# Filling the hand-over from a streamed hidden layer to a routed one: rows moved into waits, a routing begun early, transposes taken per gather

## The chip, the core and the metric

One Trainium2 chip, one of its cores, one launch of the kernel. TensorE (PE) multiplies matrices and loads weights (PEld), VectorE (DVE) does elementwise work and reductions, ScalarE (ACT) activations and copies out of PSUM, GpSimd (POOL) the indirect transfers and one reduction over partitions, SyncE (SP) the plain transfers. The metric is the device time of one execution in microseconds (us), as the median of several runs.

## The reference, cut to what matters

```python
# 1. gated linear attention, state (48 x 48) per head, 768 steps
state = f[:, :, t, :, None] * state + einsum('bhd,bhe->bhde', k[:, :, t], v[:, :, t])
y[:, :, t] = einsum('bhd,bhde->bhe', q[:, :, t], state)
# 2. x (3072 x 384):  softplus layer
g = softplus(x @ w_in)          # 384 -> 2048
x2 = g @ w_out                  # 2048 -> 384
# 3. routing by capacity, then 8 experts
logits = x2 @ w_gate            # 3072 x 8
for idx in argsort(-logits.flatten()):      # largest first
    tok, e = idx // 8, idx % 8
    if assigned[tok] < 0 and counts[e] < 384: assigned[tok] = e; counts[e] += 1
out[mask_e] = relu(x2[mask_e] @ w1[e]) @ w2[e]     # 384 -> 1024 -> 384
```

Each expert gets exactly 384 tokens. Everything is float32.

## The kernel before, in words

**Streamed part.** The 3072 tokens are cut into 8 steps of 384. A step has 16 slots (`FT`), one for each 128 hidden features. In a slot PE multiplies three k-tiles of `wi` with the step's tokens (`hidden`, L1329), ACT makes absolute value, exponential and logarithm of it (L779 to L783), DVE joins these to softplus (`hidden` of DVE, L954), and two slots later PE multiplies the result with `wo` into three PSUM banks (`project`, L1344). The routing logits come with the same product, as eight further columns of `wo`. The attention for the coming steps is laid between these slots. The loop on every engine runs over `n` from `FIRST` to `LAST`; `LAST` is 128 + 2.

**The last step.** It keeps its 16 softplus tiles (`g_last`). Its loop forms only the logits, four softplus tiles at a time, in four column groups (`last_logits`, L1359); ACT copies the four partial sums out (L837), PE adds them (`sum_quarters`, L1368), ACT writes the logits of the last 384 tokens (L839). Then come the rows of x2: `last_rows(first, count)` (L1376) does `count` of 48 products (3 token tiles with 16 softplus tiles each); each product is two matmuls in the trace. `ROWS_FIRST` = 12 of them stand ahead of the first routing, the rest between its points by the list `ROWS_BESIDE`. Each finished token tile is copied by ACT (L844) and stored by SP to `x_rows` in device memory (L520).

**Routing.** There are eight routings, one for each expert, in the order in which experts fill. DVE works in a chain of small operations, each waiting for the one before by the semaphore `s_chain` (`link`). First it finds the largest magnitude of all logits (L1012 to L1014), POOL reduces it over partitions (L722), DVE makes a power of two of it and scales the logits to `key` (L1017 to L1019). A routing (`route`) then finds each token's best open expert (L1046 to L1052), and narrows the expert's threshold in five rounds: DVE compares all tokens with 63 cuts (`above`, L1067), PE counts per expert (24 matmuls, L1418), DVE sets `flag` (L1071), PE sums over experts (L1421), DVE takes the step (`junk`, `rise`, L1072, L1073) and forms the next cuts (L1061). After the rounds come counts (L1423), ties and own positions (L1427), and the list: DVE builds a one-hot table `onelow` (L1140), PE gathers the token numbers with it (L1434), ACT writes `idx` (L851). Each exchange with PE is a point: DVE raises `s_rd`, PE waits for it in `point(kn, j)`, and raises `s_rp`. There are 14 points in a routing, numbered from 0.

**Experts.** POOL gathers the 384 rows of the expert in three indirect transfers (`rows_in`, L730) after all rows were stored, all three on one semaphore, and its weights in two (L739). PE transposes the 3 x 3 tiles of 128 x 128 (kind "T", L1445), ACT copies one k-tile after the other into `xgT` (L856), PE does 24 products of the first layer (kind "U", L1455), ACT the ReLU (L861), PE 24 products of the second (kind "D", L1464, for the last expert L1476), ACT copies the result out of PSUM (`ysb`, L872), POOL scatters it. The order of the 57 products is the list `UP_DOWN`. While expert kn computes, PE also serves the routing of expert kn+1: `beside` calls `point(kn+1, j)` and then `BESIDE[j]` products, for j from 0. `BESIDE` begins 0, 11, so both points 0 and 1 stand ahead of the nine transposes. The transposes write the PSUM banks that hold the former expert's result, and wait for its copy with `s_y`.

Of the kernel before, what the change touches and what calls it, by code (L numbers as in the profile page):

```python
# [5 lines left out]
ALU = mybir.AluOpType  # L6
# [7 lines left out]
P = 128  # L14
# [62 lines left out]
BESIDE = [0, KT * ST + 2] + [1, 4] * (ROUNDS - 2) + [1, 5] + [3, 3, 8]  # L77
# [3 lines left out]
ROWS_FIRST = 12  # L81
ROWS_BESIDE = [1, 4] * (ROUNDS - 1) + [1, 5, 3, 3]
ROWS_BESIDE += [FT * TT - ROWS_FIRST - sum(ROWS_BESIDE), 0]
# [77 lines left out]
def build(nc, q, k, v, f, w_in, w_out, w_outT, w_gate, w1, w2, cst, lmask, out):  # L161
    with ExitStack() as ctx:
# [221 lines left out]
        s_rp = sem("s_rp")  # L384
        s_list = sem("s_list")
        s_star = sem("s_star")
        s_xg = [sem(f"s_xg{i}") for i in range(2)]
        s_w1 = [sem(f"s_w1{i}") for i in range(2)]
# [314 lines left out]
        def _(pool):  # L703
# [21 lines left out]
            def rows_in(kn, par):  # L725

                pool.wait_ge(s_list, kn + 1)
                pool.sem_inc(s_mark, 1)
                for m in range(ST):
                    nc.gpsimd.indirect_dma_start(  # L730
                        out=xg[:, par, m, :], out_offset=None, in_=x2_dram,
                        in_offset=bass.IndirectOffsetOnAxis(ap=idx[:, par, m:m + 1], axis=0)).then_inc(s_xg[par], 16)
# [149 lines left out]
        def _(dve):  # L882
# [90 lines left out]

            for n in range(FIRST, LAST):
                for u, i in WEIGH[n]:
                    weigh(dve, nc.vector, u, i)
                for part_, u in PIECES.get(n - 1, []):
                    if part_ == "KV":
                        scan_states(u)
                if n == PREP_LATE:  # L980
                    late_constants()
                for u, i in PREP[n]:
                    prep_v(dve, u, i)
                if n == GATE + 1:
                    dve.wait_ge(s_gate, 1)
                    nc.vector.tensor_copy(gateT, x2_ps[:, 0, :]).then_inc(s_gateT, 1)
                elif n == GATE + 3:
                    gate_columns()
                    quarter_sum()
                if 0 <= n < FT * STEPS:  # L990
                    hidden(n)
                for part_, u in PIECES[n]:
                    if part_ == "S":
                        scores(u)


            dve.wait_ge(s_x2ev, 2 * B - 1)
            dve.wait_ge(s_last, 2)
            dve.wait_ge(s_set, 5)
            steps_done = [0, 0]  # L1000

            def note(ins):

                ins.then_inc(s_chain, 1)
                steps_done[0] += 1

            def link(ins, kn=0):

                note(ins)
                dve.wait_ge(s_chain, kn * steps_done[1] + steps_done[0])  # L1010

            link(nc.vector.tensor_scalar(t3[:, :, :], logits[:, :, :], -1.0, None, ALU.mult))  # L1012
            link(nc.vector.tensor_tensor(t3[:, :, :], t3[:, :, :], logits[:, :, :], ALU.max))
            nc.vector.tensor_reduce(big[:, 0:1], t3[:, :, :], AX.XY, ALU.max).then_inc(s_big, 1)  # L1014
            dve.wait_ge(s_big, 2)
            bits = big_all[:, :].bitcast(I32)
            link(nc.vector.tensor_scalar(bits[:, 1:2], bits[:, 0:1], 0x7F800000, None, ALU.bitwise_and))  # L1017
            link(nc.vector.tensor_scalar(bits[:, 2:3], bits[:, 1:2], -1.0, float(254 << 23), ALU.mult, ALU.add))
            link(nc.vector.tensor_scalar(key[:, :, :], logits[:, :, :], big_all[:, 2:3], None, ALU.mult))  # L1019
            note(nc.vector.tensor_copy(ones_b[:, :], ones))  # L1020
            note(nc.vector.tensor_scalar(tokno[:, :], colno, part, -float(N // 2), ALU.add, ALU.add))
            note(nc.vector.tensor_scalar(nremT[:, 0:1], part[0:E, :], -1.0, float(E), ALU.mult, ALU.add))
            note(nc.vector.tensor_copy(nremT[:, 1:2], nrem[0:E, 0:1]))
            link(nc.vector.tensor_copy(upto_b[:, :], upto))
            before = steps_done[0]
# [6 lines left out]

            def route(kn, slot):
# [3 lines left out]
                def chain(ins):  # L1037
                    link(ins, kn)

                def ready(ins, point):  # L1040
                    ins.then_inc(s_rd, 1)
                    dve.wait_ge(s_rp, kn * POINTS + point + 1)

                V = nc.vector

                chain(V.tensor_tensor(t3[:, :, :], key[:, :, :], by_expert(pen[:, :]), ALU.add))  # L1046
                chain(V.tensor_reduce(top[:, :], t3[:, :, :], AX.X, ALU.max))
                note(V.tensor_tensor(weff[:, :], top[:, :], taken[:, :], ALU.subtract))
                chain(V.tensor_tensor(t3b[:, :, :], t3[:, :, :], by_token(top[:, :]), ALU.is_ge))
                chain(V.tensor_tensor(t3[:, :, :], t3b[:, :, :], by_expert(rev), ALU.mult))  # L1050
                chain(V.tensor_reduce(bstar[:, :], t3[:, :, :], AX.X, ALU.max))
                chain(V.tensor_tensor(best[:, :, :], by_expert(rev), by_token(bstar[:, :]), ALU.is_equal))  # L1052
# [84 lines left out]
                for m in range(ST):  # L1137
                    note(V.scalar_tensor_tensor(out=where[:, :, m], in0=high[:, :], scalar=float(m),
                                                in1=tokno[:, :], op0=ALU.is_equal, op1=ALU.mult))
                V.tensor_tensor(  # L1140
                    onelow, low[:, :].rearrange("p (c o) -> p c o", o=1).broadcast_to([P, NC, P]),
                    lowno.rearrange("p (o t) -> p o t", o=1).broadcast_to([P, NC, P]), ALU.is_equal).then_inc(s_rd, 1)
# [3 lines left out]
            steps_done[0], steps_done[1] = before, steps_done[0] - before  # L1146
            for pair in range(0, E // 2 - 1):
                for par in range(2):
                    steps_done[0] = before
                    route(pair * 2 + (1 + par), 1 - par)  # L1150
            steps_done[0] = before
            route(E - 1, 1)

        @block.tensor
        def _(pe):
# [226 lines left out]
            for n in range(FIRST, LAST):  # L1382
# [19 lines left out]
                elif n >= FT * (STEPS - 1) + 2:  # L1402
                    last_logits(n - 2)
# [6 lines left out]
            def point(kn, j):  # L1410

                pe.wait_ge(s_rd, kn * POINTS + j + 1)
# [17 lines left out]
                else:  # L1430
                    if not isinstance(kn, int) or kn:
                        pe.wait_ge(s_list, kn)
                    for c in range(NC):
                        last = nc.tensor.matmul(ring[:, 2, 288:288 + ST], onelow[:, c, :], where[:, c, :],  # L1434
# [3 lines left out]
            def product(kn, par, half, m):  # L1438

                kind, a, n = UP_DOWN[m]  # L1440
                if kind == "T":
                    if (a, n) == (0, 0):
                        pe.wait_ge(s_xg[par], (half + 1) * 48)
# [4 lines left out]
                elif kind == "U":  # L1448
                    if n == 0:
                        if a == 0:  # L1450
                            pe.wait_ge(s_xgT, (kn + 1) * KT)
                            pe.wait_ge(s_w1[par], (half + 1) * 16)
                        if a >= 2:
                            pe.wait_ge(s_hr, kn * FT2 + a - 1)
                    last = nc.tensor.matmul(h_ps[:, a % 2, 0:CAP], w1_sb[:, par, n, a * P:(a + 1) * P],  # L1455
# [24 lines left out]
            def beside(kn, par, pair, routed):  # L1480

                for j in range(POINTS):
                    point(routed, j)
                    done = sum(BESIDE[:j])
                    for m in range(done, done + BESIDE[j]):
                        product(kn, par, pair, m)

            sum_quarters()
            pe.wait_ge(s_last, 2)
            last_rows(0, ROWS_FIRST)  # L1490
            for j in range(POINTS):
                point(0, j)
                last_rows(ROWS_FIRST + sum(ROWS_BESIDE[:j]), ROWS_BESIDE[j])
# [45 lines left out]
```

## Time and profile before

| what | value |
|---|---|
| time, median of 3 runs | 1075.21 us (1073.79 to 1075.77) |
| profiled execution, its own time | 1073.82 us |
| its span in the trace | 1071.6 us |
| PE busy | 1001.7 us, 93% |
| DVE busy | 538.8 us, 50% |
| ACT busy | 457.5 us, 43% |
| POOL busy | 288.3 us, 27% |

The span is the time between the first and the last event of the trace; 2.2 us of the execution's own time lie around it. Busy time of PE counts matmuls whose ends are modelled, so a busy PE can still stand still for short stretches. The eight experts begin at about 732.9 us of the span; one of them takes 41.8 us in the steady state. The granted clock (PEclk) is the share of TensorE's full 2.4 GHz: 1.00 or 0.50, and between them where a row spans a change.

### The profile page before, as it was taken

The numbers are of one execution on the slowest core, as the hardware profiler recorded it, in microseconds if no ns is written. First come the engines' busy times: TensorE is split into PE (matmuls) and PEld (weight loads), VectorE is DVE, ScalarE is ACT, GpSimd is POOL, SyncE is SP. The second block draws the span as 40 slices with busy tenths as digits, with TensorE's granted clock in tenths as the row PEclk, the third lists the DMA queues.
The fourth block names the chain that finished last, engine by engine and source line by source line (L and its number), as shares of the span: only waits on it lengthen the run. The fifth ranks groups of instructions, "written<-read, shape, count | busy, mean of one in ns | idle before, by whom it ended". The sixth has DMA issues, their size and how long they took to land.

```text
span 1071.6 us, 23067 instructions
## 1 busy us (share of the span) xinstructions
PE 1001.7 (93%) x9390; PEld 601.7 (56%) x9390; DVE 538.8 (50%) x1283; ACT 457.5 (43%) x1074; POOL 288.3 (27%) x279
## 2 busy tenths in 40 slices
PE   4659999999999999999999999896999999999996
PEld 4635656556556556566565554454555555555553
DVE  3665445445445455455455322474665756756600
ACT  3446466666666666566566536201011111111120
POOL 1053233343343344343243200002113113022121
PEclk8669999999999999999999999996999999999998
DMA  6740121211211211211210100012304314214120
GB/s 202 238 128 23 42 57 30 64 44 29 65 43 30 65 43 29 67 41 29 69 39 13 34 7 23 8 71 85 140 24 162 125 38 162 105 59 147 67 110 22
DMA packets 51304, 74.44 MB, mean 69 GB/s; under 512 B 27008, under 2 KB 45568, under 8 KB 48768
## 3 DMA queue, kind: packets, MB, share of 16 engines
q1 hardware_dynamic: 45824, 38.37, 12.1%
q0 software_dynamic: 5376, 34.61, 8.8%
q8 instruction: 74, 1.21, 0.5%
q14 instruction: 30, 0.25, 0.1%
HBM read 58.80 MB, written 9.44 MB: 64 GB/s over the span
## 4 chain that ended last, share of the span: by engine, by line
PE 90%; ACT 4%; DVE 2%; issue 1%; DMA 1%; POOL 1%; SPq 0%; DVEq 0%; POOLq 0%; ACTq 0%
PE banks L1329 24%; PE banks L1344 22%; PE banks L1455 13%; PE banks L1464 10%; PE banks L1376 3%; PE banks L1256 3%; PE banks L1418 3%; PE banks L1276 2%; PE banks L1251 2%; PE banks L1476 1%; PE banks L1293 1%; PE banks L1234 1%; PE banks L1210 1%; ACT work L856 1%; PE banks L1221 1%
## 5 line engine op out<-in xcount | busy, mean ns | idle before, releaser
L1329 PE MATMUL banks<-xT,wi 128*128 128x384 f32 x768 | 275.6, 497 | 7.2 <-DMA xT<-work 6.1
L1344 PE MATMUL banks<-wo,g 128*128 128x392 f32 x672 | 245.4, 501 | 0.0
L670 POOL TENSOR_TENSOR work<-work 128x384 f32<-128x384 f32 x112 | 130.0, 1180 | 266.7 <-ACT work L595 251.3
L1329 PEld LDWEIGHTS banks<-xT,wi 128*128 128x128 f32 x768 | 141.2, 191 | 101.4 <-issue 7.8
L1344 PEld LDWEIGHTS banks<-wo,g 128*128 128x128 f32 x672 | 121.2, 190 | 74.0
L1455 PE MATMUL banks<-work 128*128 128x384 f32 x384 | 147.4, 510 | 5.4 <-ACT work L856 5.4
L779 ACT ACTIVATE sp<-banks 128x384 f32<-128x384 f32 x128 | 62.9, 491 | 209.2 <-PE banks L1329 209.2
L954 DVE SCALAR_TENSOR_TENSOR g<-banks,sp 128x384 f32<-128x384 f32 x112 | 62.1, 555 | 153.2 <-ACT sp L783 153.2
L1464 PE MATMUL banks<-work 128*128 128x384 f32 x336 | 119.8, 492 | 0.0
L676 POOL TENSOR_TENSOR work<-work 128x384 f32<-128x384 f32 x84 | 84.9, 1026 | 123.7 <-ACT work L602 123.7
L861 ACT ACTIVATE work<-banks 128x384 f32<-128x384 f32 x64 | 31.4, 491 | 201.0 <-PE banks L1455 201.0
L1455 PEld LDWEIGHTS banks<-work 128*128 128x128 f32 x384 | 67.9, 191 | 42.4 <-ACT work L856 7.5
L543 DVE TENSOR_TENSOR work<-work 128x384 f32<-128x384 f32 x140 | 84.7, 638 | 0.0
L1464 PEld LDWEIGHTS banks<-work 128*128 128x128 f32 x336 | 62.2, 190 | 39.4
L783 ACT ACTIVATE sp<-sp 128x384 f32<-128x384 f32 x128 | 66.9, 523 | 4.1
L781 ACT ACTIVATE sp<-sp 128x384 f32<-128x384 f32 x128 | 66.9, 523 | 4.0
L739 POOL DMA_INDIRECT work<-in_w,widx x16 | 16.8, 1051 | 188.0 <-DVE widx L1098 185.6
L566 DVE TENSOR_TENSOR_SCAN work<-chunkstart,work 128x384 f32<-128x384 f32 x28 | 27.6, 986 | 63.6 <-ACT work L644 63.5
L919 DVE TENSOR_TENSOR_SCAN work<-work 112x336 f32<-112x336 f32 x32 | 40.8, 1274 | 34.1 <-ACT work L812 34.0
L1067 DVE TENSOR_TENSOR work<-weff,cand 128x1512 bf16<-128x1512 f32 x32 | 55.2, 1724 | 0.0
L945 DVE COPY_PREDICATED work<-levmask,banks 128x96 f32<-128x96 uint32 x192 | 50.6, 264 | 6.6
L1071 DVE TENSOR_SCALAR flag<-banks,nremT 8x63 bf16<-8x63 f32 x40 | 10.9, 272 | 82.4 <-PE banks L1418 82.4
(166 smaller groups left out, 1072.3 us busy)
## 6 DMA issues: line engine op xcount, KB each, us to landing
work<-in_f SPq DMA_DIRECT2D x64, 72.0 KB, 2.1
work<-in_k SPq DMA_DIRECT2D x64, 72.0 KB, 2.1
work<-in_q SPq DMA_DIRECT2D x64, 72.0 KB, 2.0
work<-in_v SPq DMA_DIRECT2D x32, 144.0 KB, 2.2
x_rows<-x2s SPq DMA_DIRECT2D x7, 576.0 KB, 3.4
xT<-work SPq DMA_DIRECT2D x96, 36.0 KB, 1.9
wi<-in_w_in SPq DMA_DIRECT2D x2, 1536.0 KB, 7.1
work<-in_w_outT SPq DMA_DIRECT2D x1, 3072.0 KB, 15.2
```

Source lines behind the costliest of these rows:

```text
L543: nc.vector.tensor_tensor(by_group(diff[:, m % 3, :], n), view, view[:, :, ref:ref + 1].broadcast_to([P, TOK // n, n]), ALU.subtract).then ...
L670: ops.tensor_tensor(dst[rows, z, :], src[rows, s, :], expo[rows, (7 * u + e) % EXPO, :], ALU.mult).then_inc(done, 1)
L676: ops.tensor_tensor(lev[rows, z, j, :].rearrange(halves, h=2, n=n), halves_of(s, n)[rows], expo[rows, (7 * u + j + 3) % EXPO, :].rearrange ...
L779: nc.scalar.activation(sp[:, m, :], h_ps[:, m, 0:TOK], ACT.Abs).then_inc(s_abs, 1)
L781: nc.scalar.activation(sp[:, m, :], sp[:, m, :], ACT.Exp, scale=-1.0).then_inc(s_ex, 1)
L783: nc.scalar.activation(sp[:, m, :], sp[:, m, :], ACT.Ln, bias=1.0).then_inc(s_ln, 1)
L954: nc.vector.scalar_tensor_tensor(out=g_last[:, ft, :] if late else g[:, n % 4, :], in0=h_ps[:, n % 2, 0:TOK], scalar=0.0, in1=sp[:, n % 2, :],
L1067: ready(V.tensor_tensor(above, weff[:, :].rearrange("p (c o) -> p c o", o=1).broadcast_to([P, NC, TMAX]), tried.rearrange("p (o t) -> p o ...
L1329: last = nc.tensor.matmul(h_ps[:, n % 2, 0:TOK], wi[:, kk, ft * P:(ft + 1) * P], xT[:, t % 2, kk, :], start=(kk == 0), stop=(kk == KT - 1))
L1344: last = nc.tensor.matmul(x2_ps[:, m, 0:OW], g[:, n % 4, m * P:(m + 1) * P], wo[:, ft, :], start=(ft == 0), stop=(ft == FT - 1))
L1455: last = nc.tensor.matmul(h_ps[:, a % 2, 0:CAP], w1_sb[:, par, n, a * P:(a + 1) * P], xgT[:, n, :], start=(n == 0), stop=(n == KT - 1))
L1464: last = nc.tensor.matmul(x2_ps[:, n, 0:DM], hid[:, a, n * P:(n + 1) * P], w2_sb[:, par, a, :], start=(a == 0), stop=(a == FT2 - 1))
```

## The change

In four places:

1. PE does three of `last_rows` in the last slot ahead of the last group of `last_logits`, two more ahead of `sum_quarters`, and seven after it (before: twelve after it).
2. DVE does the constants and, for the logits of the first seven steps, the magnitude and the best expert of each token in the slots `LAST - 11`, `- 9`, `- 7` and `- 5`. After the last step's logits it does the same for their 24 columns alone, makes `weff` straight from `top`, and writes `key` behind the first `above`. The first routing starts with its round 0.
3. The first routing's `onelow` is written in two halves, and PE begins its list after the first.
4. The first expert's transposes go gather by gather, each gather with a semaphore of its own; for experts 1 to 6 the three transposes of the first k-tile stand between points 0 and 1; for every expert the first three products of the first layer each wait for their own k-tile of `xgT` (before: the first waited for all three).

```diff
-BESIDE = [0, KT * ST + 2] + [1, 4] * (ROUNDS - 2) + [1, 5] + [3, 3, 8]
+BESIDE = [ST, KT * ST - ST + 2] + [1, 4] * (ROUNDS - 2) + [1, 5] + [3, 3, 8]
-ROWS_FIRST = 12
+ROWS_FIRST = (3, 2, 7)
...
-                        in_offset=bass.IndirectOffsetOnAxis(ap=idx[:, par, m:m + 1], axis=0)).then_inc(s_xg[par], 16)
+                        in_offset=bass.IndirectOffsetOnAxis(ap=idx[:, par, m:m + 1], axis=0)
+                    ).then_inc(s_xg[par] if kn else s_xg_first[m], 16)
...
+            def best_of(cs):
+                V = nc.vector
+                link(V.tensor_reduce(top[:, cs], logits[:, cs, :], AX.X, ALU.max))
+                link(V.tensor_tensor(t3b[:, cs, :], logits[:, cs, :], of_token(top, cs), ALU.is_ge))
+                link(V.tensor_tensor(t3[:, cs, :], t3b[:, cs, :], of_expert(rev, cs), ALU.mult))
+            def first_of(cs):
+                V = nc.vector
+                link(V.tensor_reduce(bstar[:, cs], t3[:, cs, :], AX.X, ALU.max))
+                note(V.tensor_tensor(best[:, cs, :], of_expert(rev, cs), of_token(bstar, cs), ALU.is_equal))
+            def magnitude(cs, out):
+                link(nc.vector.scalar_tensor_tensor(out=t3[:, cs, :], in0=logits[:, cs, :], scalar=-1.0,
+                                                    in1=logits[:, cs, :], op0=ALU.mult, op1=ALU.max))
+                return nc.vector.tensor_reduce(out, t3[:, cs, :], AX.XY, ALU.max)
+            earlier, later = slice(0, NC - TT), slice(NC - TT, NC)
...
+                if n == LAST - 11:
+                    routing_constants()
+                elif n == LAST - 9:
+                    dve.wait_ge(s_x2ev, STEPS - 1)
+                    link(magnitude(earlier, big[:, 1:2]))
+                elif n == LAST - 7:
+                    best_of(earlier)
+                elif n == LAST - 5:
+                    first_of(earlier)
...
             dve.wait_ge(s_last, 2)
+            link(magnitude(later, big[:, 2:3]))
+            nc.vector.tensor_tensor(big[:, 0:1], big[:, 1:2], big[:, 2:3], ALU.max).then_inc(s_big, 1)
+            best_of(later)
+            first_of(later)
             dve.wait_ge(s_big, 2)
...
-            link(nc.vector.tensor_scalar(key[:, :, :], logits[:, :, :], big_all[:, 2:3], None, ALU.mult))
+            link(nc.vector.tensor_scalar(weff[:, :], top[:, :], big_all[:, 2:3], None, ALU.mult))
...
                 elif n >= FT * (STEPS - 1) + 2:
+                    if n == LAST - 1:
+                        last_rows(0, ROWS_FIRST[0])
                     last_logits(n - 2)
...
+                if kind == "T" and kn == 0:
+                    a, n = n, a
                 if kind == "T":
+                    if kn == 0:
+                        if a == 0:
+                            pe.wait_ge(s_xg_first[n], 16)
+                    elif (a, n) == (0, 0):
+                        pe.wait_ge(s_xg[par], (half + par) * 48)
...
-                            pe.wait_ge(s_xgT, (kn + 1) * KT)
                             pe.wait_ge(s_w1[par], (half + 1) * 16)
...
+                    if a == 0:
+                        pe.wait_ge(s_xgT, kn * KT + n + 1)
...
+                beside_ = BESIDE if kn else [0, BESIDE[0] + BESIDE[1]] + BESIDE[2:]
...
+            last_rows(ROWS_FIRST[0], ROWS_FIRST[1])
             sum_quarters()
             pe.wait_ge(s_last, 2)
-            last_rows(0, ROWS_FIRST)
+            last_rows(sum(ROWS_FIRST[:2]), ROWS_FIRST[2])
```

## Rows read from the trace of the kernel before

**Rows 1.** Window of the hand-over: us, then busy (count) per engine, granted clock, DMA
```profile
675.30:680.20 4.90, 1.66 (x15) 0.88 (x15) 0.83 (x2) 2.22 (x5) 0.00 (x0) 1.00 0.00 0
```
**Rows 2.** Timeline, hand-over: start, us, engine, line, operation, count [idle before, releaser]
```profile
677.56 0.83 PE L1359 MATMUL banks<-work,wo 128*8 128x384 f32 x8 [2.28 <-DVE work L954]
...
679.09 0.81 PE L1368 MATMUL banks<-sumq,g 128*128 128x8 f32 x6 [0.70 <-ACT g L837]
...
680.18 9.70 PE L1376 MATMUL banks<-wo,work 128*128 128x384 f32 x24 [0.28 <-ACT logits L839]
680.22 0.26 DVE L1012 TENSOR_SCALAR t<-logits 128x192 f32<-128x192 f32 x1 [2.71 <-ACT logits L839]
...
681.81 0.15 DVE L1017 TENSOR_SCALAR big_all<-big_all 128x1 int32<-128x1 int32 x1 [0.55 <-POOL big_all L722]
...
685.63 1.73 DVE L1067 TENSOR_TENSOR work<-weff,con 128x1512 bf16<-128x1512 f32 x1
...
689.81 0.92 PE L1418 MATMUL banks<-work,best 128*8 128x63 bf16 x24
...
690.76 0.27 DVE L1071 TENSOR_SCALAR flag<-banks,nremT 8x63 bf16<-8x63 f32 x1 [3.40 <-PE banks L1418]
```
**Rows 3.** Windows of PE alone: us, busy (count), granted clock, DMA
```profile
682.00:683.00 1.00, 1.00 (x3) 0.50 0.00 0
...
741.00:742.00 1.00, 1.00 (x3) 0.64 0.00 0
```
**Rows 4.** Groups of DVE, 680 to 724, by shape: busy us, mean ns
```profile
L1047 DVE TENSOR_REDUCE top<-t 128x24 f32<-128x192 f32 x2 | 0.7, 353 | 0.1
...
L1048 DVE TENSOR_TENSOR weff<-top,taken 128x24 f32<-128x24 f32 x2 | 0.4, 182 | 0.1
```
**Rows 5.** Timeline, last step, DVE's shortest wait ahead of a softplus tile
```profile
672.12 0.56 DVE L954 SCALAR_TENSOR_TENSOR work<-banks,sp 128x384 f32<-128x384 f32 x1 [1.38 <-ACT sp L783]
```
**Rows 6.** Timeline, a round of the first routing
```profile
702.10 1.72 DVE L1067 TENSOR_TENSOR work<-weff,cand 128x1512 bf16<-128x1512 f32 x1
...
703.96 0.91 PE L1418 MATMUL banks<-work,best 128*8 128x63 bf16 x24
```
**Rows 7.** The chain that ended last, in order of time: start, us, what
```profile
721.71 3.06 DMA x_rows<-x2s
```
**Rows 8.** Timeline, first expert's start
```profile
732.88 2.18 PE L1445 MATMUL banks<-ident,work 128*128 128x128 f32 x9 [3.59 <-DMA work<-x_rows,idx]
733.82 1.77 ACT L856 ACTIVATE work<-banks 128x384 f32<-128x384 f32 x3 [9.77 <-PE banks L1445]
```
**Rows 9.** Timeline of PE, same place
```profile
735.64 1.65 PE L1455 MATMUL banks<-work 128*128 128x384 f32 x2 [0.58 <-ACT work L856]
```
**Rows 10.** Timeline, boundary of expert 0 to expert 1
```profile
776.91 1.13 ACT L872 ACTIVATE work<-banks 128x1152 f32<-128x1152 f32 x1 [5.31 <-PE banks L1464]
```
**Rows 11.** Timeline of PE, the same boundary
```profile
778.09 0.20 PE L1421 MATMUL banks<-flag,ones_b 8*128 8x63 bf16 x1 [0.37 <-ACT work L872]
778.22 1.20 PE L1445 MATMUL banks<-ident,work 128*128 128x128 f32 x9
780.11 1.56 PE L1455 MATMUL banks<-work 128*128 128x384 f32 x4 [0.69 <-ACT work L856]
781.60 0.92 PE L1418 MATMUL banks<-work,best 128*8 128x63 bf16 x24
```
**Rows 12.** Timeline of DVE, the same boundary
```profile
779.17 1.72 DVE L1067 TENSOR_TENSOR work<-weff,cand 128x1512 bf16<-128x1512 f32 x1
```
**Rows 13.** Line L730, 24 gathers: issue to landing; timeline of POOL, expert 1's last gather
```profile
DMA to landing us min/median/max: 2.9/3.2/4.4
...
773.58 0.95 POOL L730 DMA_INDIRECT work<-x_rows,idx  x1 [0.31 <-issue]
```
**Rows 14.** Timeline, last expert's start
```profile
1028.99 1.17 PE L1445 MATMUL banks<-ident,work 128*128 128x128 f32 x9 [1.31 <-ACT work L872]
...
1030.85 15.75 PE L1455 MATMUL banks<-work 128*128 128x384 f32 x48 [0.69 <-ACT work L856]
```

## What was predicted, before the changed kernel had run

> **What bounds the kernel now.** The first view is the page's table of busy time: PE 93%, nothing else above 50%. So I looked for the places where PE stands still or is slow and did not price anything on other engines unless PE waits for it. The windows by stage come next. The steady slots and the experts keep PE nearly full; the weak place is the hand-over from the last softplus tile to the first routing, where PE is busy for 1.66 of 4.90 us [rows 1]. The timeline shows why: 2.28 us waiting for the last tile, then 0.83 us of logits, 0.70 us for ACT's copy, the small sum, 0.28 us for ACT's logits [rows 2]. It also leaves a second cost: after this pause the granted clock is 0.50, half of 2.4 GHz, and comes back at about 683.7 [rows 3]. The twelve products of `last_rows` behind it take 9.63 us (680.18 to 689.81), where 24 products at full clock take 15.75 us, 0.65 each [rows 2, 14], so twelve would take 7.8: the slow clock costs 1.7 to 1.8 us.
>
> DVE is not the bound at the first point. Its first `above` is done at 685.63 + 1.73 = 687.36, and it then waits 3.40 us for PE's count, which stands behind the twelve products [rows 2]. From there on DVE is: an `above` ends at 703.82 and PE's count starts at 703.96, 0.14 later [rows 6], in every round. So the rest of the first routing moves with point 0, and with it the last rows of x2. The chain of waits then runs through the store of these rows (3.06 us) [rows 7], the gather, nine transposes, ACT's copies and the first product of the first layer, which begins 2.76 us after the first transpose [rows 8, 9].
>
> **Part 1, five products moved ahead.** PE is free from about 675.28 to 677.56. Three products at 0.65 are 1.95 us, so they end at about 677.2, 0.3 before the last tile; their softplus tiles have been there for long. They cost nothing. If the cover were 1 us shorter, the logits would be 0.7 us later. The next two, 1.30 us, start when the logit group has been issued, at 677.56 + 0.83 = 678.39, and end at 679.69. `sum_quarters` would have run at 679.09 [rows 2], so it and the logits are 0.60 us late. `last_rows` resumes at 680.18 + 0.60 = 680.78, with seven products left: 4.55 us at full clock, 685.33. Point 0 is then at about 685.4 instead of 689.81: 4.4 us earlier. Of this 3.25 are the five products, minus 0.60, and 1.75 the clock. I take it that the clock does not fall, since PE is then busy for all but about 0.35 and 0.3 us between 675.3 and 680.8, while the granted clock was still 1.00 over the whole stretch that was idle for two thirds [rows 1], and fell only at its end. With the fall as before, point 0 gains 2.7.
>
> The Trainium skill (TensorE: Matmul & The Clock Gate, "What's actually happening") says that the throttled clock is the default and that activity releases it. The rows agree as to the fall; by this rule the fuller stretch keeps 2.4 GHz and the sum is the one with 4.4.
>
> **Part 2, the routing begun early.** The early work sits in DVE's waits between softplus tiles; the shortest of these is 1.38 us [rows 5]. The 168-column operations cost less than the 0.353 us of their 192-column form [rows 4]; the largest slot has three of them, at most 0.36 each with 0.04 between: 1.2 us. It fits by 0.2, and the slots between 1.38 ones are longer. Cost nothing; without that cover the four slots would be some 3.5 us of DVE, of which PE would see a part. After the late logits the old path takes 680.22 to 685.63, 5.41 us [rows 2]. The new one has eleven small operations (magnitude 3, best expert 5, power of two 2, `weff` 1) at 0.182 and 0.04: 2.4 us; POOL's reduction, for which DVE waited 0.55 us [rows 2], lies beside five of them. So `above` begins at 680.82 + 2.4 = 683.2 and ends at 684.95, still 0.4 us ahead of PE at 685.4. The whole early start is thus worth nothing by itself: it keeps DVE from becoming the bound once part 1 has gone in (with the old path DVE would be done at 687.96, and point 0 at 688.1, a gain of 1.7 only). `key`, 0.32 us, hides in DVE's wait for PE.
>
> A rule speaks against such splitting: the Trainium skill (VectorE: DVE Perf Modes, "The TRN2 errata — SBUF-src ops pay a fixed extra latency per instruction") has it that many small tiles pay a fixed price each. The rows agree: an eighth of the columns costs 0.182 against 0.353 us, not 0.044 [rows 4]. By columns alone the eleven would be 0.9 us; by the rule and the rows they are 2.4, and even so they end before PE.
>
> **Part 3, `onelow` in halves.** The list is finished about 0.4 us earlier. The chain waits for the stored rows, not for the list [rows 7]: nothing. If the list were the later one, the gain would be at most that 0.4.
>
> **Part 4, first expert.** Transposes go at 2.18 / 9 = 0.24 us, and ACT's first copy started 0.94 after the first transpose, that is 0.21 after the third [rows 8]. Six transposes now run before the last gather lands. From its landing: 0.24, 0.21, a copy of 0.49 and 0.06 make 1.0 us to the first product, instead of 2.76: 1.75 gained. The two later copies (0.49 each) hide behind products that take 1.3 us at the half clock. That clock lasts until about 741.7 [rows 3]. If its return does not move with the product, the 1.75 us are half-speed time and worth 0.9; if it does, 1.75. I take 1.6, as I see no reason for it to stand still.
>
> The Trainium skill (same page as above, "Part 4: PE-mode transpose") says that transposes do not count as activity for the clock. The trace agrees in that nine transposes from 732.88 left the clock at 0.50; by this rule the return goes with the first product, and the term is 1.75.
>
> **Part 4, experts 1 to 6.** Before, `flag`'s matmul is at 778.09, released together with the transposes by the copy that ends at 776.91 + 1.13 = 778.04 [rows 10, 11]. Now three transposes (1.20 / 9 = 0.13 each, 0.40) go first and wait for the same copy: `flag` is at about 778.57. DVE's `above` was done at 780.89 [rows 12], now 0.48 later, 781.37, and the count at 781.37 + 0.15 = 781.52, against 781.60 before [rows 11]. PE is no longer late: transposes end at 779.4, first product at 779.45 rather than 780.11, two products done at 780.75, and it waits for DVE. So two thirds of a microsecond of PE are freed and the wait is handed to DVE: 0.08 a boundary, 0.5 in six. Bounds: if the switch between the kinds of matmul costs 0.2 more, -0.7; if `flag` is not delayed, 0.55 each, 3.3.
>
> **Part 4, last expert.** No points stand there. Nine transposes take 1.17 us and the first product follows 1.86 after the first of them [rows 14]. Now it follows when PE is through: 0.7 gained.
>
> **Sum.** 4.4 + 1.6 + 0.5 + 0.7 = 7.2 us. Against the profiled execution's 1073.82 (span 1071.6 and 2.2 around it) that is 1066.6. This execution lies 1.4 below the median of the runs shown, 1075.21; from the median it is 1068.0, which I predict.
>
> **Rivals.** *The clock falls all the same:* the two short pauses with the small-column matmuls between them may be enough. For it: PE's 0.81 us of `sum_quarters` are eight columns wide. Price 1.7, and gain 5.5: 1069.7.
>
> *The early transposes hold the routing up:* DVE bounds the rounds [rows 6], so each 0.1 us on `flag` counts in full. With 0.45 more per boundary than I have, six are 2.7, gain 4.5: 1070.7. Against it: the transposes' pace is read, and only the switch is not.
>
> *The change doesn't do what it says at the first gather:* gathers land nearly together and the k-tile waits give little, so that only part 1 and the last expert count: 4.4 + 0.7, 1070.1. For it: indirect transfers land 2.9 to 4.4 us after issue, a spread as large as the distance of two issues [rows 13].
>
> *Slower:* the transposes ahead of point 1 also wait for the gather. Before, a late gather held up PE, but DVE went on. The last gather of expert 1 is issued at 773.58 and lands after the typical 3.2 us [rows 13] at 776.8, 1.3 us before the copy lets the transposes go. From a landing time of 4.5 us the wait counts, and each microsecond above it costs 6 us over the six boundaries; at 5.7 the gain of 7.2 is gone, and at 6.5 the sum is 6 x 2.0 - 7.2 = 4.8 slower, 1080.0. Against it: the longest of the 24 landings was 4.4 [rows 13], and nothing in the change adds traffic there.
>
> **Chances.** Forecast as summed (gain of 6.2 to 9): 0.62. Clock falls: 0.12. Transposes hold the routing up: 0.11. Gather gives little: 0.08. Slower by the gather, or a gain so small that it is lost: 0.07. What can be told from no change is 0.2%, 2.2 us. All but the last are faster: 0.93, and of that last 0.04 go to no difference and 0.03 to slower. The range goes from 1065.2 (clock returns early for the first expert, boundaries give 0.3 each) to 1071.2, below which the three middle cases lie with their scatter.
>
> **What the changed kernel's profile would show.** The clock at 1.00 through the logits and the first rows; the first count of routing 0 within 0.2 us of the end of seven products, and DVE waiting some 1.3 us for it instead of 3.40; three `last_rows` in the former 2.28 us pause; softplus tiles of the last step at unchanged distances; the first product of expert 0 at 1.0 us after the last gather's first transpose; boundary to boundary 41.7 us instead of 41.8; the last expert's first product straight behind the transposes. The forecast is wrong if the rounds stop being bound by DVE, if the clock shows 0.50 after 680, or if `flag` comes later than 0.5 us after the copy of the former expert.

## The result and the profile after

The changed kernel takes 1064.89 us in the median of four runs (1064.45 to 1066.36), the kernel before 1074.83 beside it: ratio 0.9914, with a 95% interval of 0.9898 to 0.993, so 7.5 to 11 us less. The forecast was 1068.0, from 1065.2 to 1071.2; the median is 0.3 us below the lower end. A second series of the same kernel gave 1065.90 (ratio 0.9918). The profiled execution took 1064.89 us and its span is 1063.1, against 1071.6. Around the span lie 1.8 us, before 2.2; that is so in every execution on record, 1.75 to 1.85 us for the changed kernel and its variants, 2.1 to 2.25 for the kernel before.

The hand-over, by the timeline of the changed kernel (start, us, engine, line, operation, count, and in brackets the idle time before it with its releaser):

```profile
676.07 2.10 PE L1421 MATMUL banks<-wo,work 128*128 128x384 f32 x6
...
678.52 0.83 PE L1404 MATMUL banks<-work,wo 128*8 128x384 f32 x8 [0.35 <-DVE work L959]
...
679.28 1.56 PE L1421 MATMUL banks<-wo,work 128*128 128x384 f32 x4
...
681.69 4.78 PE L1421 MATMUL banks<-wo,work 128*128 128x384 f32 x14 [0.28 <-ACT logits L844]
...
683.76 1.73 DVE L1114 TENSOR_TENSOR work<-weff,con 128x1512 bf16<-128x1512 f32 x1
...
686.40 0.92 PE L1466 MATMUL banks<-work,best 128*8 128x63 bf16 x24
...
687.35 0.27 DVE L1118 TENSOR_SCALAR flag<-banks,nremT 8x63 bf16<-8x63 f32 x1 [1.63 <-PE banks L1466]
```

The three products stand in the old 2.28 us pause, of which 0.35 is left [rows 2]; the seven others end at point 0. From the last softplus tile (677.91, before 676.95) to point 0 it is 8.49 us, before 12.86. DVE waits 1.63 us for PE, not 3.40. The granted clock, in windows of one microsecond of PE (us, busy (count), clock, DMA share, GB/s), did not fall here, where it stood at 0.50 before [rows 3]:

```profile
683.00:684.00 1.00, 1.00 (x4) 1.00 0.00 0
731.00:732.00 1.00, 1.00 (x4) 0.50 0.98 397
732.00:733.00 1.00, 1.00 (x26) 0.84 0.18 74
```

The first expert, by the timeline (answering to [rows 8, 9]):

```profile
721.86 0.95 POOL L734 DMA_INDIRECT work<-x_rows,idx  x1 [7.61 <-DMA x_rows<-x2s]
...
724.87 0.94 POOL L734 DMA_INDIRECT work<-x_rows,idx  x1 [0.30 <-issue]
...
727.97 0.90 PE L1503 MATMUL banks<-ident,work 128*128 128x128 f32 x3 [0.41 <-DMA work<-x_rows,idx]
728.48 1.25 ACT L861 ACTIVATE work<-banks 128x384 f32<-128x384 f32 x3 [8.09 <-PE banks L1503]
...
729.12 2.90 PE L1514 MATMUL banks<-work 128*128 128x384 f32 x4 [0.24 <-ACT work L861]
```

Only three transposes are left when the last gather lands, and the first product follows their first by 1.15 us instead of 2.76.

The boundary of expert 0 to 1, by the timeline (answering to [rows 10 to 12]):

```profile
769.19 1.13 ACT L877 ACTIVATE work<-banks 128x1152 f32<-128x1152 f32 x1 [5.32 <-PE banks L1523]
...
770.46 0.52 PE L1503 MATMUL banks<-ident,work 128*128 128x128 f32 x3 [0.47 <-ACT work L877]
...
770.91 0.20 PE L1469 MATMUL banks<-flag,ones_b 8*128 8x63 bf16 x1
...
771.75 1.46 PE L1514 MATMUL banks<-work 128*128 128x384 f32 x4
...
771.99 1.72 DVE L1114 TENSOR_TENSOR work<-weff,cand 128x1512 bf16<-128x1512 f32 x1
...
773.86 0.91 PE L1466 MATMUL banks<-work,best 128*8 128x63 bf16 x24 [0.65 <-DVE work L1114]
```

`flag`'s matmul comes 0.59 us after the copy's end (770.32), where it came 0.05 after it, and PE now waits 0.65 us for DVE's `above`. Two lines of the chain of waits (start, us, what) show what a whole expert takes, 41.78 us, before 41.80:

```profile
763.35 5.82 PE banks L1523 x18
805.13 5.82 PE banks L1523 x18
```

The last expert's start, by the timeline of PE (answering to [rows 14]): the first product comes 1.20 us after the first transpose, before 1.86.

```profile
1021.15 1.17 PE L1503 MATMUL banks<-ident,work 128*128 128x128 f32 x9 [1.31 <-ACT work L877]
1022.35 15.72 PE L1514 MATMUL banks<-work 128*128 128x384 f32 x48
```

Where the 8.5 us between the two spans lie, stage by stage, as differences of such starts; the third column is a second execution of the kernel before (experiment 4):

| stage | before | before, second profile | after |
|---|---|---|---|
| start of the span to the last softplus tile | 676.95 | 679.29 | 677.91 |
| last softplus tile to point 0 | 12.86 | 12.86 | 8.49 |
| point 0 to ACT's copy of the last rows | 31.39 | 31.37 | 31.37 |
| that copy to the first gather's issue | 4.41 | 4.14 | 4.09 |
| first to third gather's issue | 3.87 | 2.89 | 3.01 |
| third gather's issue to the transpose it lets go | 3.40 | 3.04 | 3.10 |
| that transpose to the first product | 2.76 | 2.76 | 1.15 |
| first product to the second `flag` matmul | 5.81 | 5.21 | 4.65 |
| from there to expert 0's last 18 matmuls | 29.46 | 29.42 | 29.41 |
| six experts | 250.80 | 250.80 | 250.69 |
| to the end | 49.89 | 51.62 | 49.23 |

Four terms are the same in every execution of one kernel and differ between the kernels: 4.37 (last softplus tile to point 0), 1.61 (transpose to first product), 0.11 (six experts), and of the last line the 0.66 by which the last expert's first product follows its first transpose sooner. They make 6.75 us. The rest is within 0.05 us of equal, or changes from one execution to the next of the same kernel.

### The profile page after: what moved, and what is told of

Read it like the earlier page. It is cut to its first block, busy times and chain, and to the rows that moved or that the text cites. A ratio compares the mean times of both kernels' runs of the same rounds, so it can differ in the third digit from the quotient of the medians.

```text
span 1063.1 us, 23083 instructions
## 1 busy us (share of the span) xinstructions
PE 999.7 (94%) x9390; PEld 601.1 (57%) x9390; DVE 539.1 (51%) x1297; ACT 457.4 (43%) x1074; POOL 290.1 (27%) x279
## 4 chain that ended last, share of the span: by engine, by line
PE 89%; DVE 3%; ACT 3%; issue 1%; DMA 1%; SPq 1%; POOL 1%; DVEq 0%; POOLq 0%; ACTq 0%
PE banks L1374 24%; PE banks L1389 22%; PE banks L1514 12%; PE banks L1523 10%; PE banks L1301 3%; PE banks L1421 3%; PE banks L1466 3%; PE banks L1321 2%; PE banks L1296 2%; PE banks L1535 1%; PE banks L1338 1%; PE banks L1279 1%; PE banks L1255 1%; DVE work L1114 1%; PE banks L1266 1%
## 5 line engine op out<-in xcount | busy, mean ns | idle before, releaser
L599 ACT ACTIVATE work<-work 128x384 f32<-128x384 f32 x112 | 51.8, 509 | 0.8 <-DVE work L547 0.8
```

## The experiments

Each kernel is the changed one with one edit, unless said otherwise. My theory was the sum of the prediction. It had left the surplus over 7.2 us open, and the rival for that was that the change had also sped up the gathers or the clock's return at the first expert.

**1. All transposes of experts 1 to 6 behind point 1.**

```diff
-BESIDE = [ST, KT * ST - ST + 2] + [1, 4] * (ROUNDS - 2) + [1, 5] + [3, 3, 8]
+BESIDE = [0, KT * ST + 2] + [1, 4] * (ROUNDS - 2) + [1, 5] + [3, 3, 8]
```

> The change, but with all nine transposes of experts 1 to 6 behind point 1 again. Theory (the routing's chain through DVE bounds the rounds, and the three early transposes hold flag up): flag's matmul comes back to within 0.1 us of the copy of the former expert's result (0.59 after it in the changed kernel), the next count follows 0.5 us earlier, the period of an expert falls from 41.78 to 41.3 us, and the time is 2.9 us below the changed kernel, about 1062.0. Rival (PE bounds the boundary, the transposes must be early): period 41.8, time 1065 or a little more.

1061.62 us (ratio 0.9879, 0.9862 to 0.9895), 3.3 below the changed kernel. Its boundary by the timeline, then two lines of its chain of waits:

```profile
770.51 0.20 PE L1469 MATMUL banks<-flag,ones_b 8*128 8x63 bf16 x1 [0.37 <-ACT work L877]
...
771.59 1.72 DVE L1114 TENSOR_TENSOR work<-weff,cand 128x1512 bf16<-128x1512 f32 x1
...
773.46 0.92 PE L1466 MATMUL banks<-work,best 128*8 128x63 bf16 x24
```

```profile
763.49 5.82 PE banks L1523 x18
804.72 5.82 PE banks L1523 x18
```

The copy ended at 770.46, `flag`'s matmul starts 0.05 later, and an expert takes 41.23 us: 0.55 less, six times. The theory stands. Waiting for the single k-tile gives 0.57 us an expert (41.80 in the kernel before, 41.23 here), and the three early transposes take 0.55 of it back. This version beats both kernels.

**2. DVE's routing begun after the last logits, in the old order and full width.**

```diff
-                if n == LAST - 11:
-                    routing_constants()
-                elif n == LAST - 9:
-                    dve.wait_ge(s_x2ev, STEPS - 1)
-                    link(magnitude(earlier, big[:, 1:2]))
-                elif n == LAST - 7:
-                    best_of(earlier)
-                elif n == LAST - 5:
-                    first_of(earlier)
...
-                if kn:
+                if True:
                     chain(V.tensor_tensor(t3[:, :, :], key[:, :, :], by_expert(pen[:, :]), ALU.add))
```

Behind the logits the old operations over all 192 columns stand again (not shown above).

> The change, but DVE does the whole of the routing's start after the last logits, in the old order and full width. Theory (part 2 only keeps DVE from becoming the bound): the first above begins 5.4 us after the logits instead of 2.1, point 0 is bound by DVE and comes 2.5 us later than in the changed kernel (7.3 instead of 4.7 after the logits), the time is 2.5 us above it, about 1067.4. Rival (part 2 is idle cover only, PE bounds point 0 anyway): no difference to 1064.9.

1068.62 us (ratio 0.9947, 0.993 to 0.9963). Point 0 came 7.51 us after the logits (counted from the start of ACT's copy of them, here and below), 2.55 later than in the changed kernel, and PE now waited for DVE (timeline):

```profile
686.87 1.73 DVE L1107 TENSOR_TENSOR work<-weff,con 128x1512 bf16<-128x1512 f32 x1
...
688.75 0.92 PE L1459 MATMUL banks<-work,best 128*8 128x63 bf16 x24 [2.48 <-DVE work L1107]
```

So part 2 is worth 2.55 us, but only because part 1 made PE early. The medians differ by 2.7 to 3.7, as their scatter allows.

**3. All twelve products behind the logits.**

```diff
-ROWS_FIRST = (3, 2, 7)
+ROWS_FIRST = (0, 0, 12)
```

> The change, but all twelve products stand behind the logits again. Theory: PE idles in the hand-over, the granted clock falls to 0.50 for over 3 us of the twelve products, point 0 comes 4.4 us later than in the changed kernel (2.65 of it the products, net, and 1.75 the clock), time about 1069.3. Rival (the clock does not depend on it, or DVE's early start is what carries the gain): 2.6 us or less, 1067.5 or below.

1070.29 us (ratio 0.995, 0.9933 to 0.9967), 4.4 above the second series of the changed kernel and 5.4 above the first. Point 0 is 12.86 us behind the last softplus tile again, though DVE was ready as early as in the changed kernel, and the clock fell again (windows of PE):

```profile
682.00:683.00 1.00, 0.72 (x2) 0.78 0.00 0
683.00:684.00 1.00, 1.00 (x3) 0.50 0.00 0
684.00:685.00 1.00, 1.00 (x3) 0.50 0.00 0
685.00:686.00 1.00, 1.00 (x3) 0.51 0.00 0
```

This is half speed from about 682.6 to 686.0, which costs 1.7 us. The five products (3.25), less the 0.55 by which the logits were late, and these 1.7 make 4.4, against the 4.37 measured. Without the filled pause, part 2 gains nothing; without part 2, the filled pause gains 1.8.

**4. The kernel before once more.** No edit.

> The kernel before, unchanged, for a second profile. It tells what in the first expert's start is chance. Theory (separate semaphores cannot change the transfers): the stretch from ACT's copy of the last rows to the last gather's first transpose, 11.7 us in the first profile of before and 10.2 in that of the changed kernel, differs between executions of one kernel, and so does the moment at which the clock is back; here anything from 10 to 12 us. Rival (the change shortened it): 11.7 again, and the clock back 6 us after the first product again.

1074.83 us. The stretch from the last copy to the last gather's first transpose was 10.07 us, against 11.68 and 10.20: chance, as the theory had it. POOL's first gather took 2.2 to 2.5 us in seven of the fourteen profiles and 0.95 to 1.06 in the other seven, and the third was issued 3.8 to 4.0 or 2.9 to 3.1 us after the first. Long ones occurred in this kernel's first profile and in experiments 3, 7, 8, 9 and 10, with separate semaphores as well as without. What I had not looked for stood at the end: the last expert's first layer ran with the clock at 0.50 for more than 3 us (windows of PE of this second profile).

```profile
1031.00:1032.00 1.00, 1.00 (x2) 0.50 0.53 197
1033.00:1034.00 1.00, 1.00 (x3) 0.50 0.28 106
```

**5. The changed kernel once more.** No edit.

> The changed kernel, unchanged, for a second profile and for its time beside that of the variants. Theory: what differs between two executions of one kernel are the start (the last softplus tile at 677 to 679 us), the issue of the first expert's gathers (2.9 to 4.0 us from the first to the third), their landing, and where the clock falls and returns; what the change did is fixed: point 0 at 4.96 us after the last logits, first product 1.15 after the last gather's first transpose, period 41.78. Rival (the separate semaphores or the fuller hand-over also shorten the gathers): 3.0 from first to third gather in every run with them and 3.9 in every run without.

1065.90 us (ratio 0.9918, 0.9902 to 0.9935). Point 0 at 4.96 us, first product at 1.15, period 41.78: fixed, as expected. The last softplus tile stood at 678.82, 0.9 later than in the first profile.

**6. Parts 1 to 3 alone**, twice: `BESIDE`, the gathers' semaphore, the transposes' order and the wait for `xgT` as before the change.

```diff
-                    ).then_inc(s_xg[par] if kn else s_xg_first[m], 16)
+                    ).then_inc(s_xg[par], 16)
...
-                if kind == "T" and kn == 0:
-                    a, n = n, a
...
+                            pe.wait_ge(s_xgT, (kn + 1) * KT)
                             pe.wait_ge(s_w1[par], (half + 1) * 16)
...
-                    if a == 0:
-                        pe.wait_ge(s_xgT, kn * KT + n + 1)
```

> Parts 1 to 3 alone; transposes, gathers and waits on the k-tiles as before the change. Theory: first product 2.76 us after the first transpose again (1.6 lost), the last expert's 1.86 again (0.7 lost), boundaries at 41.80, so 2.4 us above the changed kernel, 1067.3, and 7.6 below before, which includes what the earlier fall of the clock costs. Rival (part 4 also brought the clock back earlier by a microsecond or more): 4 us above the changed kernel, 1069.

1069.88 us (ratio 0.9959, 0.9945 to 0.9973): 4.0 above experiment 5, not 2.4. The 2.4 are there by stages: 1.61, 0.66, and 0.11 in six experts. The rest is at the last expert, where the rival did not look for it (timeline of PE):

```profile
1023.76 1.17 PE L1497 MATMUL banks<-ident,work 128*128 128x128 f32 x9 [1.31 <-ACT work L877]
1025.62 17.44 PE L1507 MATMUL banks<-work 128*128 128x384 f32 x48 [0.69 <-ACT work L861]
```

The 48 matmuls took 17.44 us instead of 15.72, the price of the fallen clock. That is not all: the stretch from the first product to the second `flag`, where the rival's effect would be, was 5.48 us against 4.73 in experiment 5. In the two profiles this is made up for by a last softplus tile that stood 0.8 earlier here (678.00 against 678.82), so the rival is not refuted.

> head_only once more, for the clock at the last expert. So far the last expert's first layer took 17.44 us in two of the four profiles in which PE waited 1.9 us from the first transpose to the first product there, and 15.72 in all nine in which it waited 1.2. Theory (the longer wait lets the clock fall in a part of the executions): executions fall into two sets 1.7 us apart, and this profile shows 15.75 or 17.44. Rival (the fall is tied to something else than this wait): nothing here decides it, but a time near 1068 with 15.75 and one near 1070 with 17.44 would tie the two together.

1069.79 us (1069.63 to 1069.93), and 17.44 us again. In profiles where the first product is 1.9 us behind the first transpose the clock fell in three of five (here both times, and in the second of the kernel before); in those with 1.2 us, in none of nine. Three falls spread over fourteen profiles by chance would all lie among these five in 10 of 364 cases. Two clean sets 1.7 us apart did not show in this kernel's times; seven of its nine lie between 1069.63 and 1069.93, as they would if nearly every execution had the fall.

**7. The first product waits for all three k-tiles.**

```diff
+                            pe.wait_ge(s_xgT, (kn + 1) * KT)
                             pe.wait_ge(s_w1[par], (half + 1) * 16)
...
-                    if a == 0:
-                        pe.wait_ge(s_xgT, kn * KT + n + 1)
```

> The change, but the first product waits for all three k-tiles again. Theory: the early transposes alone cost the routing 0.5 us, and PE's first product is 0.65 us later and now binds: period about 42.0 to 42.3, the last expert 0.67 later, the first expert 0.3 to 0.8 later, in all 2.5 to 4.5 us above the changed kernel, 1067.4 to 1069.4. Rival (the waits on k-tiles are hidden by DVE's chain in experts 1 to 6): period 41.8, only the first and last expert lose, 1066.2.

1070.33 us (ratio 0.9958, 0.9944 to 0.9972), with runs from 1067.59 to 1071.77; 4.4 above experiment 5. By its profile, which took 1068.40, an expert takes 41.97 us (chain of waits below), 1.1 more in six, the first product is 0.67 later at the first expert and 0.67 at the last: 2.5 in all.

```profile
765.02 5.82 PE banks L1522 x18
807.00 5.82 PE banks L1522 x18
```

The theory's range for the period began at 42.0, 0.03 too high, but the direction is its own and not the rival's. In the profile the clock did not fall at the last expert, so it does not hold the further 1.9 us of the median; three of the six times lie at 1071.3 to 1071.8, two or more above the others, which a fall there would explain. These three had a mean granted clock of 0.965 to 0.966, the other three of 0.968 to 0.969, so they spent longer at half speed; where, was not recorded. That it was at the last expert is argued, not seen.

**8. The first expert's transposes wait for all three gathers.** The edit is the first half of that of experiment 6.

> The change, but the first expert's transposes wait for all three gathers and go by k-tile again. Theory: the nine transposes at 0.24 us stand behind the last landing, the first copy starts after the third of them: first product about 2.25 us after the first transpose (nine transposes 2.18 bind) instead of 1.15 behind the last gather's first, 1.1 us lost, about 1066.0. Rival (the clock returns earlier because six transposes run earlier): the clock is back 1 us or more later behind the first product as well, 2 us lost.

1066.47 us (ratio 0.9925, 0.9908 to 0.9941), 0.6 above experiment 5. The first product is 1.98 us behind the first transpose, so 0.83 is lost, less than the 1.1 expected: the product needs only the first k-tile, and starts while the last transposes drain (timeline of PE).

```profile
729.85 2.19 PE L1497 MATMUL banks<-ident,work 128*128 128x128 f32 x9 [3.27 <-DMA work<-x_rows,idx]
731.83 2.05 PE L1508 MATMUL banks<-work 128*128 128x384 f32 x4
```

The rival does not show: from the first product to the second `flag` it was 3.67 us, shorter than in any other profile, and the clock was back 1.2 us behind the product (at about 733.0) and not later. One profile can't rule the rival out, as that distance scatters by 3 us among the profiles with separate gathers. Of the 1.61 us at the first expert, 0.83 are the gathers' and the rest the k-tiles'.

**9. Six products behind the logits, the seventh in the first round**, on top of experiment 1, and experiment 1 beside it.

```diff
-ROWS_FIRST = (3, 2, 7)
-ROWS_BESIDE = [1, 4] * (ROUNDS - 1) + [1, 5, 3, 3]
+ROWS_FIRST = (3, 2, 6)
+ROWS_BESIDE = [1, 5] + [1, 4] * (ROUNDS - 2) + [1, 5, 3, 3]
```

> As flag_first, and six instead of seven products of last_rows behind the logits, the seventh in the first round. Theory (PE bounds point 0, DVE's above is done 0.9 us ahead of it): point 0 at 4.3 us after the logits instead of 4.96; the round with one product more takes 4.85 instead of 4.76; 0.5 us below flag_first. Rival (DVE is as late as PE): point 0 stays at 4.9, nothing gained.

> flag_first once more, beside its variant, for a time from the same chip and a second profile. Theory: period 41.23 us again, the last expert's products at full clock (15.7 us for 48 matmuls) as its wait is 1.2 us; 1061 to 1062. Rival (the fall of the clock there depends on chance alone and not on the length of the wait): 17.4 us in some of the profiles with the short wait too.

1063.31 us with six, 1063.37 with seven in the same series: nothing gained. Point 0 did come 0.65 us earlier, at 4.31. But the first round, which I took for one bound by DVE, took 5.24 us (first fence, with six) instead of 4.64 (second, with seven), in the timelines of PE:

```profile
686.98 0.92 PE L1466 MATMUL banks<-work,best 128*8 128x63 bf16 x24
...
692.22 0.92 PE L1466 MATMUL banks<-work,best 128*8 128x63 bf16 x24
```

```profile
686.87 0.92 PE L1466 MATMUL banks<-work,best 128*8 128x63 bf16 x24
...
691.51 0.92 PE L1466 MATMUL banks<-work,best 128*8 128x63 bf16 x24
```

Both theory and rival missed: the first is right on point 0, but a product moved into the round costs 0.60 of its 0.65 us there. PE's slack in that round is thus 0.05 us, not the 0.5 that I had read out of the gaps. The period was 41.23 in both. `flag_first` itself is 1.8 us slower here than in its own series, with its first gathers 4.02 us apart (3.12 there) and the clock later back; its last expert ran at full clock.

**10. `onelow` and the list in one piece.**

```diff
-                for c in range(0, NC, NC // 2):
-                    V.tensor_tensor(
-                        onelow[:, c:c + NC // 2],
...
+                V.tensor_tensor(
+                    onelow, low[:, :].rearrange("p (c o) -> p c o", o=1).broadcast_to([P, NC, P]),
```

> The change, but onelow in one piece and PE's list behind it, as before. Theory (the gather waits for the stored rows, not for the list): ACT writes the token numbers 0.4 us later, the first gather is issued 4.0 to 4.5 us after the copy of the last rows as in all runs, no difference beyond the scatter of 1064.5 to 1066.7. Rival (the list is on the path): the first gather 0.4 us later.

1066.84 us in two runs (1066.50 and 1067.17). ACT wrote the token numbers 2.69 us after starting the copy of the last rows instead of 2.45, and the first gather was issued 4.26 after it, inside 3.97 to 4.57 of the other profiles. Part 3 is worth nothing that can be seen.

## Why the prediction was right, and where not

- **What bounds the kernel, and the pause.** Right. Point 0 came 4.37 us earlier, forecast 4.4: five products, less the 0.6 us by which the logits are late (0.55), and the clock (1.7), which stayed at 1.00.
- **Part 2.** Right: `above` began 2.32 us after the start of ACT's logits copy, where the prediction's working gives 2.7, and PE was the later one at point 0. The step's claim that the early work costs nothing is right but for 0.07 us: the last step's distance between two groups of hidden products grew from 9.32 (656.99 to 666.31) to 9.39 once, at the magnitude. Experiment 2 gave 1.8 us of gain without it, where the prediction had 1.7.
- **Part 3.** Right, nothing (experiment 10).
- **First expert.** The wait was forecast as 1.75 and measured as 1.61, with the first product 1.15 us behind the transpose and not 1.0. The sum took 1.6, as an allowance for a clock that might not come back earlier with the product; that it equals the 1.61 is luck. The clock came back 6.1 and 4.5 us behind the first product in the two profiles of the kernel before, and 3.2 and 3.4 us in the two of the changed one, so no allowance was needed, but it keeps no fixed distance from the product either (1.2 to 6.1 us in all fourteen profiles).
- **Boundaries of experts 1 to 6.** The term of 0.08 a boundary was mis-sized: 0.02, that is 0.11 us in six instead of 0.5. `flag`'s matmul was 0.59 instead of 0.53 us behind the copy, and so met one of the prediction's own signs of being wrong (later than 0.5), which its own working met already. The bound for the case in which `flag` is not held up, 0.55 each, is what experiment 1 measured.
- **Last expert.** The 0.7 of the wait is right (0.66). What the prediction failed to see is the second term: after the old stretch of 1.9 us from transpose to product at this place the clock falls in some executions, which costs 1.7 us, and the first profile of before happened to be one without. The prediction priced a fall of the clock in the hand-over only.
- **The sum and its base.** The four lasting terms are 6.75 us, against 7.2. The rest of the 9.9 us between the medians is not in a step of the kernel. The prediction saw that its profile lay 1.4 below the median and carried the difference unchanged to the result. This was the step that failed: part of it was time that the change removes in some executions (the fall of the clock at the last expert), so it should have been priced by how often it happens. Three of five against none of nine makes that about 1 us in the mean, a rough estimate, as the five profiles are of three kernels. The stretch from the first product to the second `flag` is 5.2 to 5.8 us (mean 5.5) in the four profiles without part 4, and 4.25 to 5.7 (mean 5.0) in the eight that have the first expert's part of it whole: perhaps half a microsecond. Together 8.3. A further 0.4 us lies outside the span: the prediction carried its 2.2 us over, and it was 1.8. With it the terms make about 8.6, inside the interval of 7.5 to 11. The medians are 9.9 us apart in the first series and 8.7 (1074.63 and 1065.90) in that of experiment 5, so what is left is 0.1 to 1.3 us and stays open; the starts, gathers and landings scatter by more than that, and no run separates them. What the 0.4 us outside the span is, no trace shows.
- **The rivals.** The clock fell in the hand-over in none of the eleven profiles with part 1 and in all three without it. The early transposes did hold the routing up, by 0.55 us where the sum had priced 0.48, so the rival's 0.45 more did not come. The first expert's gathers did not land together: six of its nine transposes had run when the last one landed. No gather was late at the boundaries. But the margin of 1.3 us that the prediction read at one boundary is smaller at the fourth, where the last gather landed 0.2 to 0.8 us ahead of the copy's end.

## What to carry to other kernels

A wait moved from one engine to another is only worth what the second engine can spare: here the 0.57 us an expert that waiting for one k-tile gives was lost again, but for 0.02, because three transposes stood in front of a 63-column matmul for which the other engine's chain was waiting. In a chain that goes back and forth, put the small answer first and the bulk behind it. When a pause is filled, count the slower clock that follows it, and look for other pauses of its kind whose fall shows only in some executions; one profile is not enough for those.

## What the runs showed of the hardware that I had not expected

Behind PE's two pauses at the last expert (1.31 us of waiting, nine transposes, 0.69 us of waiting) the granted clock fell to 0.50, of the two levels the 1.2 GHz one, in three of five profiles, which cost 1.7 us each time (17.44 against 15.75 us for 48 matmuls); with the second pause gone it stayed at 2.4 GHz in nine of nine. The Trainium skill (TensorE: Matmul & The Clock Gate, "Part 4: PE-mode transpose") says that transposes do not count as activity for the clock; this case agrees in that 1.17 us of transposes between the pauses did not keep it up in those three, but no run tells this from the length of the pauses alone. The first of the first expert's three indirect gathers kept POOL for 0.95 to 1.06 us in seven profiles and for 2.2 to 2.5 in seven others, and the third was then issued about 1 us later. Both lengths occur in profiles of one and the same kernel (the one before, and that of experiment 1), so the kernel does not decide it.
